# Attention and two expert layers on one core: tail logits placed among the first expert tile's products, record loads reordered, one scaling moved to GpSimd

### What is the reference?

```python
# 1. chunked attention: 8 batches x 8 heads, 576 positions in chunks of 64, head size 64
scores = scale * (q_c @ k_c^T);  attn = softmax(scores);  x = (attn @ v_c) as rows, 4608 x 512
# 2. dense layer, 512 -> 2048 -> 512
r = np.maximum(x @ w_in, 0.0);  x = (s * (r * r) + b) @ w_out
# 3. routed layer: 8 experts, 512 -> 1024 -> 512, one expert for each row with x @ w_skip > 0
out = x.copy()
e_idx = np.argmax(xc @ w_gate, axis=1);  gate_w = softmax(xc @ w_gate)[e_idx]
h = np.maximum(xc[mask] @ w1[e], 0.0);  y[mask] = gate_w[mask, None] * (h @ w2[e])
out[do_compute] = xc + y
```

### What does the change do?

The tail logits' three groups of eight products, one group for each 128 rows, are now each preceded by one of the four steps of the first expert tile's `up`. `rank` of the last tile moves from ahead of the last step of that `up` to behind the first step of the second `up`, and writes to a PSUM bank of its own (y_ps[1]). Tiles 0 and 1 are written out, and in them tile 1's first transposes and products stand a little otherwise; the rows of tile 2 are turned later, between tile 1's `down` products. SyncE's queue loads the records of the third tile as soon as the last records are stored, ahead of the wait for the bounds, and those of the fourth tile ahead of two loads of weights. GpSimd gathers tile 2 without waiting for the bounds. VectorE makes the bounds in two pieces with other work between them. At the start, GpSimd scales the sixth chunk too, and TensorE makes the first step of the dense tile's `into_h` ahead of that chunk's transposes.

```diff
@@ -211,8 +211,8 @@
         first_av = [bank[:, 0:4 * CHUNK] for bank in (av_ps, y_ps[1])]
 
         logits_ps = s_ps[:, 0:SUB * (E + 1)]
-        rank_ps = t_ps[:, 2 * P:2 * P + SUB * E]
-        total_ps = t_ps[:, 2 * P + SUB * E:2 * P + SUB * E + E]
+        rank_ps, tail_rank_ps = (bank[:, 2 * P:2 * P + SUB * E] for bank in (t_ps, y_ps[1]))
+        total_ps, tail_total_ps = (bank[:, 2 * P + SUB * E:2 * P + SUB * E + E] for bank in (t_ps, y_ps[1]))
 
 
         zeros_ready = sem("zeros_ready")
@@ -489,18 +489,22 @@
             for j in range(4, EXPERT_JOBS - 1):
                 load_weights(sp, SOON, j)
 
+            sp.wait_ge(records_out, 16 * SUB * TILES)
+            load_records(2, P)
             sp.wait_ge(bounds_ready, 1)
             first_end = sp.value_load(bounds[0:1, 1:2], min_val=3, max_val=N // P + E)
             second_end = sp.value_load(bounds[0:1, 2:3], min_val=4, max_val=N // P + E)
-            sp.wait_ge(records_out, 16 * SUB * TILES)
-            with sp.Fori(2, first_end) as t:
-                load_records(t, t * P - P)
+            with sp.If(first_end > 3):
+                with sp.Fori(3, first_end) as t:
+                    load_records(t, t * P - P)
+            load_records(first_end, REGION + P)
             sp.wait_ge(soon_done[1], EXPERT_JOBS - 1)
             load_weights(sp, SOON, 0)
             sp.wait_ge(soon_done[1], EXPERT_JOBS)
             load_weights(sp, SOON, 1)
-            with sp.Fori(0, second_end - first_end) as t:
-                load_records(first_end + t, REGION + P + t * P)
+            with sp.If(second_end > first_end + 1):
+                with sp.Fori(1, second_end - first_end) as t:
+                    load_records(first_end + t, REGION + P + t * P)
             with sp.Fori(2, E) as e:
                 lo = sp.value_load(bounds[0:1, bass.ds(e, 1)], min_val=2, max_val=N // P + E)
                 hi = sp.value_load(bounds[0:1, bass.ds(e + 1, 1)], min_val=3, max_val=N // P + E)
@@ -601,7 +605,7 @@
                                    ALU.subtract).then_inc(early_done, 1)
 
             for step in range(CPT + 2):
-                if step < CPT - 1:
+                if step < CPT:
                     first_normalise(step)
                 if step >= 2:
                     split_half(step - 2)
@@ -637,9 +641,11 @@
             gather(16, TILES - 1)
             gather(32, TILES - 1)
             send_records(TILES - 1)
+            gather(48, TILES)
+            scatter(48)
             pool.wait_ge(bounds_ready, 1)
             last = pool.value_load(bounds[0:1, E + 2:E + 3], min_val=64, max_val=16 * (N // P + E + 2))
-            with pool.Fori(48, last, 16) as count:
+            with pool.Fori(64, last, 16) as count:
                 gather(count, TILES)
                 scatter(count)
             scatter(last)
@@ -741,17 +747,17 @@
                     if f == FT - 1:
                         mm.then_inc(x2_done, 1)
 
-            def rank(r):
+            def rank(r, ranks=rank_ps, totals=total_ps):
 
                 pe.wait_ge(chosen_done, r + 1)
                 ch = [chosen[:, t, :] for t in range(SUB)]
                 for t in range(SUB):
-                    col = rank_ps[:, t * E:(t + 1) * E]
+                    col = ranks[:, t * E:(t + 1) * E]
                     pe.matmul(col, before[:, :], ch[t], start=True, stop=t == 0)
                     for earlier in range(t):
                         pe.matmul(col, ones[:, :], ch[earlier], start=False, stop=earlier == t - 1)
                 for t in range(SUB):
-                    mm = pe.matmul(total_ps, ones[:, :], ch[t], start=t == 0, stop=t == SUB - 1)
+                    mm = pe.matmul(totals, ones[:, :], ch[t], start=t == 0, stop=t == SUB - 1)
                 mm.then_inc(ranked, 1)
 
             def tile(i, z, attend, route):
@@ -800,8 +806,9 @@
             first_attention("C", CPT - 2)
             warm(2)
             first_attention("D", CPT - 2)
+            into_h(0, 0, 0, range(1), end=FIRST_PART)
             first_attention("C", CPT - 1)
-            into_h(0, 0, 0, range(KT // 2), end=FIRST_PART)
+            into_h(0, 0, 0, range(1, KT // 2), end=FIRST_PART)
             first_attention("D", CPT - 1)
             into_h(0, 0, 0, range(KT // 2, KT), end=FIRST_PART)
             warm(1)
@@ -814,8 +821,8 @@
             ht_ps = [s_ps, av_ps]
 
             def turn_rows(k):
-                if isinstance(k, int):
-                    pe.wait_ge(route_step, ROUTE_STEPS * (TILES - 2 + min(k, 1)) + RANKS_READ)
+                if isinstance(k, int) and k == 0:
+                    pe.wait_ge(route_step, ROUTE_STEPS * (TILES - 2) + RANKS_READ)
                 pe.wait_ge(rows_in, 16 * k + 16)
                 for kt in range(KT):
                     mm = pe.transpose(t_ps[:, kt * P:(kt + 1) * P], x_rows[:, kt * P:(kt + 1) * P], ident[:, :])
@@ -894,20 +901,45 @@
                 for kt in range(KT):
                     mm = pe.transpose(y_ps[t][:, kt * P:(kt + 1) * P], x2_sb[:, t, kt * P:(kt + 1) * P], ident[:, :])
                 mm.then_inc(tail_turned, 1)
+            weights_by(0, EXPERT_JOBS // 4)
             pe.wait_ge(cols_in, 16)
+            pe.wait_ge(xl_done, 1)
             for t in range(SUB):
+                up(1, 0, range(t, t + 1))
                 pe.wait_ge(tail_kept, t + 1)
                 for kt in range(KT):
                     mm = pe.matmul(logits_ps[:, t * (E + 1):(t + 1) * (E + 1)], tail_x[:, t, kt, :], gate_cols[:, kt, :],
                                    start=kt == 0, stop=kt == KT - 1)
             mm.then_inc(tail_done, 1)
-            weights_by(0, EXPERT_JOBS // 4)
-            pe.wait_ge(xl_done, 1)
-            up(1, 0, range(KT - 1))
-            rank(TILES - 1)
-            up(1, 0, range(KT - 1, KT))
-            expert_tile(0, 0, 1, 0, True)
-            expert_tile(1, 1, 0, 1)
+            up(1, 0, range(SUB, KT))
+            weights_by(0, EXPERT_JOBS // 2)
+            up(1, 1, range(1))
+            rank(TILES - 1, tail_rank_ps, tail_total_ps)
+            turn_h(0, 0)
+            up(1, 1, range(1, KT))
+            turn_rows(1)
+            weights_by(0, EXPERT_JOBS)
+            pe.wait_ge(hl_done, 1)
+            pe.wait_ge(y_ready, 32)
+            down(1, range(ET // 2))
+            turn_h(0, 1)
+            weights_by(1, EXPERT_JOBS // 4)
+            first_half(1, 0)
+            pe.wait_ge(hl_done, 2)
+            down(1, range(ET // 2, ET))
+            turn_h(1, 0)
+            weights_by(1, EXPERT_JOBS // 2)
+            up(0, 1)
+            weights_by(1, EXPERT_JOBS)
+            pe.wait_ge(hl_done, 3)
+            pe.wait_ge(y_ready, 48)
+            down(0, range(ET // 4))
+            turn_rows(2)
+            down(0, range(ET // 4, ET // 2))
+            turn_h(1, 1)
+            first_half(2, 1)
+            pe.wait_ge(hl_done, 4)
+            down(0, range(ET // 2, ET))
             pe.wait_ge(bounds_ready, 1)
 
             def expert(e, par, more):
@@ -1108,15 +1140,15 @@
                 act.wait_ge(tail_turned, t + 1)
                 keep(tail_x[:, t, :, :], y_ps[t][:, :]).then_inc(tail_kept, 1)
             split2(0, 1, EXPERT_JOBS - 1)
+            split2(1, 0, EXPERT_JOBS - 2)
             route_exp(TILES - 1)
             relu2(0, 0)
             hi_of_h(0, 0)
+            split2(1, 0, EXPERT_JOBS - 1)
             relu2(0, 1)
             hi_of_x(1)
             copy_next(1)
-            split2(1, 0, EXPERT_JOBS - 2)
             hi_of_h(0, 1)
-            split2(1, 0, EXPERT_JOBS - 1)
             relu2(1, 0)
             ends = []
             expert_tile(1, 1, 0, False, False, ends=ends)
@@ -1184,11 +1216,6 @@
                     if c >= 1:
                         dve.wait_ge(probs_done, c)
                     dve.reciprocal(row_inv[:, :], row_sum_eps[:, :]).then_inc(inv_done, 1)
-                    if c == CPT - 1:
-                        dve.wait_ge(inv_done, c + 1)
-                        inv = row_inv[:, :].unsqueeze(2).broadcast_to([P, 4, CHUNK])
-                        dve.tensor_tensor(probs[:, c % 2, :, :], probs[:, c % 2, :, :], inv,
-                                          ALU.mult).then_inc(probs_done, 1)
                 if stage == "D":
                     hi, lo = (w[:, 0, :, c * CHUNK:(c + 1) * CHUNK] for w in (TH1, TL1))
                     dve.wait_ge(x_hi, c + 1)
@@ -1258,7 +1285,7 @@
                 dve.tensor_tensor(chosen[:, :, :], onehot[:, :, :], per_token(active[:, :]), ALU.mult).then_inc(chosen_done, 1)
                 step(7, dve.tensor_scalar(far[:, :], active[:, :], -FAR, FAR, ALU.mult, ALU.add))
 
-            def route_b(r):
+            def route_b(r, ranks=rank_ps, totals=total_ps):
 
                 def step(n, ins):
                     ins.then_inc(route_step, 1)
@@ -1273,11 +1300,11 @@
                 step(11, dve.tensor_copy(record[:, :, 0], token_f[:, :]))
                 dve.wait_ge(ranked, r + 1)
```

(56 more changed lines are left out.)

### Where does the old version spend its time?

One profiled execution on the slowest core, in us unless ns is written; L12 is line 12 of the kernel. 1 busy time (PEld: TensorE's weight loads), 2 busy tenths in 40 slices (PEclk: granted clock), 3 DMA queues, 4 the chain that ended last, 5 costly groups with the idle time before them and its releaser, 6 DMA issues.

```text
span 1329.7 us, 20965 instructions
## 1 busy us (share of the span) xinstructions
PE 1321.7 (99%) x7058; PEld 1168.2 (88%) x7058; DVE 919.8 (69%) x2112; ACT 766.9 (58%) x1867; POOL 310.5 (23%) x273
## 2 busy tenths in 40 slices
PE   8999999999999999999999999999999999999999
PEld 7989989999998999999999999988788878888887
DVE  5877879688787968778796878867639772322232
ACT  5986757576675757667575756645538652222222
POOL 5542222121222212131221212111111111111111
PEclk9999999999999999999999999999899999999999
DMA  7531303031130312112130312143719641111110
GB/s 290 176 109 41 99 29 99 22 106 37 42 98 28 100 32 96 36 53 87 33 105 23 97 35 70 46 143 72 253 57 324 240 145 48 41 46 40 47 39 27
DMA packets 61579, 116.81 MB, mean 88 GB/s; under 512 B 11848, under 2 KB 20296, under 8 KB 61360
## 3 DMA queue, kind: packets, MB, share of 16 engines
q1 hardware_dynamic: 44496, 81.11, 18.8%
q10 hardware_dynamic: 10880, 20.97, 4.5%
q0 software_dynamic: 6112, 13.56, 3.2%
HBM read 91.28 MB, written 27.08 MB: 89 GB/s over the span
## 4 chain that ended last, share of the span: by engine, by line
PE 96%; DVE 2%; ACT 1%; issue 0%; POOL 0%; DVEq 0%; ACTq 0%
PE h_ps L724 30%; PE y_ps L739 29%; PE h_ps L835 13%; PE y_ps L849 13%; PE av_ps L705 3%; PE s_ps L689 3%; PE t_ps L696 1%; PE t_ps L821 1%; PE s_ps L843 1%; PE av_ps L843 1%; DVE weights_lo L1201 0%; DVE g_lo L1216 0%; PE h_ps L653 0%; PE s_ps L901 0%; ACT soft L948 0%
## 5 line engine op out<-in xcount | busy, mean ns | idle before, releaser
L1237 DVE CUSTOM_DVE_ANT_0 products<-scratch,wide 128x512 f32<-128x512 f32 x297 | 287.2, 967 | 7.8
L724 PE MATMUL h_ps<-rows_t_hi,weights_lo 128*128 128x384 f32 (+1 forms) x772 | 261.0, 338 | 0.0
L724 PE MATMUL h_ps<-rows_t_hi,weights_hi 128*128 128x384 f32 (+1 forms) x772 | 260.2, 337 | 0.0
L724 PE MATMUL h_ps<-rows_t_lo,weights_hi 128*128 128x384 f32 (+1 forms) x772 | 259.0, 335 | 0.0
L1000 ACT ACTIVATE scratch<-h_ps 128x384 f32<-128x384 f32 x192 | 94.4, 492 | 283.2 <-PE h_ps L724 281.1
L739 PE MATMUL y_ps<-weights_hi,g_lo 128*128 128x512 f32 x576 | 228.1, 396 | 0.9 <-DVE g_lo L1216 0.9
L739 PE MATMUL y_ps<-weights_lo,g_hi 128*128 128x512 f32 x576 | 226.5, 393 | 0.0
L739 PE MATMUL y_ps<-weights_hi,g_hi 128*128 128x512 f32 x576 | 226.0, 392 | 0.0
L1216 DVE TENSOR_TENSOR g_lo<-scratch,g_hi 128x384 fp32r<-128x384 f32 x192 | 119.9, 625 | 81.7 <-ACT g_hi L931 79.3
L547 POOL TENSOR_TENSOR qk_lo<-qk_raw,qk_hi 128x768 fp32r<-128x768 f32 x66 | 124.9, 1892 | 134.7 <-ACT qk_hi L931 134.7
L724 PEld LDWEIGHTS h_ps<-rows_t_hi,weights_lo 128*128 128x128 f32 x772 | 145.1, 188 | 11.9 <-DVE rows_t_lo L1165 4.5
(11 more groups left out here) (177 smaller groups left out, 2407.4 us busy)
## 6 DMA issues: line engine op xcount, KB each, us to landing
qk_raw<-in_qk SPq DMA_DIRECT2D x66, 384.0 KB, 3.0
expert_raw<-in_w ACTq DMA_DIRECT2D x25, 512.0 KB, 5.9
expert_raw<-in_w SPq DMA_DIRECT2D x21, 512.0 KB, 5.3
out<-scratch SPq DMA_DIRECT2D x12, 768.0 KB, 3.8
x_rows<-scratch SPq DMA_DIRECT2D x12, 768.0 KB, 6.0
v_raw<-in_v SPq DMA_DIRECT2D x66, 128.0 KB, 2.0
scratch<-in_w ACTq DMA_DIRECT2D x15, 512.0 KB, 5.6
wide<-in_w_out SPq DMA_DIRECT2D x7, 512.0 KB, 4.5
```

What stands on the lines that cost most here:

```text
L724: mm = pe.matmul(h_ps[f % 2][:, begin:end], w[:, f // PAIR, kt, fs], x[:, z, kt, begin:end], start=kt == 0 and n == 0, stop=kt == KT - 1 a ...
L1237: dve.tensor_tensor_reduce(products[:, :], x2_sb[:, t, :], gate_w[:, e, :], 1.0, 0.0, ALU.mult, ALU.add, logits[:, t, e:e + 1]).then_inc(d ...
```

### What were the times without the change?

| | before |
|---|---|
| time, median of 3 (lowest to highest) | 1331.51 us (1330.63 to 1332.04) |
| profiled execution: its time, its span | 1331.49 us, 1329.7 us |
| granted TensorE clock, mean of the span | 0.997 |
| TensorE busy | 1321.7 us, 99% |
| VectorE, ScalarE, GpSimd busy | 919.8, 766.9, 310.5 us |

### What was predicted before the run?

TensorE, busy 99% of the span, was taken to bound the kernel, so gains come from idle or low-clock stretches. Start 0.7 + waits 1.6 + clock 3.0 - 0.6 = 4.7 us off: 1326.8 us, range 1325.0 to 1329.8.

### What happened to the run time?

Run time stayed within half a per cent, down by 0.3%.

| | before | after |
|---|---|---|
| median (lowest to highest) | 1331.08 us (1329.74 to 1332.1), 8 executions | 1327.02 us (1326.7 to 1328.17), 8 executions |
| profiled execution: its time, its span | 1331.49 us, 1329.7 us | 1326.89 us, 1325.1 us |
| granted TensorE clock, mean of the span | 0.997 | 1.000 |

What follows compares the result with a forecast made beforehand.

Steps and rivals of the forecast that it cites:

- The start: At the start, GpSimd instead of VectorE scales the sixth chunk, ending most of TensorE's 1.02 us idle: 0.7 us off.
- Filling the two waits at the tail: At the tail, products of the first and second `up` fill TensorE's 0.90 and 0.69 us waits: 1.6 us off.
- The nine wide products at the low clock: Behind the tail logits, nine wide products took 4.04 us at the 1.2 GHz level; clock staying up gives 2.0 us.
- The narrow products: The 24 tail logits, 3.98 us before, were expected to gain about 1.0 us from the clock staying up.
- switching between wide and narrow and for a wait of `rank`: At the tail, wide/narrow switches and `rank`'s short wait for the route, nine small VectorE steps: 0.6 us allowed against the gain.
- off TensorE's path: Records' loads and gathers were said not to hold TensorE; their earlier start should keep it so; no us given.
- the lead of 4 us: TensorE was expected to run some 4 us ahead, with the earlier records' loads and gathers still off its path.
- The rival that was named: Tail clock falls anyway, over `up` products at 0.22 us each, eating the idle gains: 1332 us; chance within 0.2%: 0.17.

### Why the forecast of 4.7 us off was right, and what it had wrong

**What was forecast and measured.** The forecast was 1326.8 us, 4.7 us below 1331.51 us. The median after is 1327.02 us: 4.06 us below the median of the kernel before in the same comparison, and 4.6 us below the median of all 70 executions of that kernel in the later comparisons (1331.6 us); the spans of the two profiles differ by 4.6 us too.

**The main cause.** TensorE no longer falls to half its clock at the tail, and its idle time there fell from 1.59 us (two waits) to 0.56 us. The kernel before made 24 narrow gate products (9 columns) in one block, behind an idle gap of 0.90 us, and TensorE's granted clock fell from the 2.4 GHz level to the 1.2 GHz level during them, 1.4 us behind their start, and stayed there over the nine wide products behind them: 0.78 over 942 to 951 us, with wide products 0.45 us each instead of 0.23. With three wide products of the first expert tile ahead of every eight narrow ones, the clock stayed at 1.00. That this is the cause was shown both ways. With the logits put back into one block ahead of the wide products, and all else of the change kept, the clock was below 1.000 in 10 of 10 executions and the time 1329.41 us. With useless wide products put ahead of and between the narrow ones of the kernel before, it was 1.000 in 10 of 10. The kernel before shows the price by itself: of 70 executions on three chips, 50 had a mean clock of 0.997 and a median of 1331.9 us, and 6 had 1.000 and a median of 1329.6 us. So in the kernel before the clock is worth about 2.3 us, half of the gain; at the same clock of 1.000 the kernel after is still 2.5 us faster (1327.0 beside 1329.6 us), by the filled waits, the start and cheaper narrow products. The Trainium skill says in "TensorE: Matmul & The Clock Gate", Part 1, that in the three kernels measured there the throttle was only seen at half and at full rate, 1.2 and 2.4 GHz; this trace agrees, with wide products 0.43 or 0.23 us apart and hardly anything between.

**The terms of the sum.**
- The start was forecast at 0.7 us, by scaling the sixth chunk on GpSimd. TensorE's first product of the dense layer's second half starts 0.61 us earlier in the profile (27.39 instead of 28.00 us), 0.58 us with the start's edits alone. Right, though by medians alone it could not be told from nothing (ratio 0.9983 to 1.0002).
- Filling the two waits at the tail was forecast to give 1.6 us. The 0.90 us ahead of the logits became 0.20 us, and the 0.69 us for the relu went: 1.4 us.
- The nine wide products at the low clock were forecast to give 2.0 us. They took 4.04 us, and nine at 0.23 us are 2.07 us: right.
- The narrow products were forecast to give 1.0 us, a figure for which the forecast shows no working, and gave 1.59 us (3.98 to 2.39 us). This term was too small.
- Against these, 0.6 us were set aside for switching between wide and narrow and for a wait of `rank`. The nine wide products among the narrow ones take 2.54 instead of 2.07 us, and `rank` waits 0.36 us for the route (eight VectorE steps behind the logits, not nine as the forecast says): 0.8 us. This term was too small as well.
- A loss was not in the sum: in tile 1, with the third tile's rows turned in the middle of `down`, the chain is 0.3 us longer (12.66 instead of 12.34 us from the transposes of tile 1 to those of tile 2).

From the turning of the first expert rows to the first `down`, TensorE needs 12.09 us instead of 16.32 us: 4.2 us where 4.0 us were forecast. Less the 0.3 us, and with the start's 0.6 us, these are the 4.6 us of the spans. That the sum came within 0.1 us of it is luck in part: the terms that were too small stand on both sides and nearly cancel.

**The step that was wrong though the time was right.** The forecast called the loads of the records and the gathers off TensorE's path, and expected this to last with TensorE some 4 us ahead. In the kernel before they were off it by only 1.2 us: the third tile's gathered rows landed at 970.0 us and TensorE turned them at 971.11 us. So without the new order the lead of 4 us would have met them. With the interleaving put into the kernel before and nothing reordered, the time was 1332.46 us (ratio 1.0007, 0.9998 to 1.0017): TensorE waited 1.5 us for those rows, 1.1 us for the route's flags and 0.9 us for a low part. With the kernel after and only the third tile's records loaded behind the bounds again, it was 1332.14 and, in a second build with one wait of ScalarE moved, 1331.76 us (ratio 1.0005, 0.9995 to 1.0014). There the load went out 2.9 us later, the gather fell among two loads of weights, and TensorE waited 2.5 us. In 17 of the 20 executions of these two builds the clock was lower as well; at the second build's median that is 1.7 us more (1332.0 beside 1330.3 us). One profile shows such a fall, but at the start, behind 2.85 us of idle time there; where it fell in the others is not shown. The two parts are not alike: the interleaving gives nothing without the order, while the change without the interleaving still gave 2.2 us (1329.41 us, ratio 0.9972 to 0.9991), its start, order of records and later waits together.

**Why the kernel before gains by the clock and not by the interleaving** is an estimate from these rows. It may gain the 1.2 us of slack and what the last logit ends earlier. At the high clock a block of 24 narrow products took 2.82 instead of 3.98 us, 1.2 us earlier: 2.3 us in sum, as its executions at 1.000 show. With wide products among them the last logit ends 0.2 us later than before, which leaves 0.9 us; the profile gained 0.8 us up to the third tile.

**What shortened that chain.** From the last narrow product to the turning of the gathered rows it took 20.5 us with the old order and at most 17.1 us with the new one. By the profiles 1.2 us come from VectorE, which no longer splits 1024 columns of weights (1.23 us) between the halves of the route. The rest is in the transfers. With the old order the load that waits for the last scatter of records went out 5.2 us behind that scatter's start (4.8 us in the kernel before), with the new one 3.9 us. The gather took 4.1 us with the old order, where one load of weights had been issued 2.3 us ahead of it and another followed 0.3 us behind, 5.3 us where two such loads were issued within half a us of it, and 2.9 to 3.3 us in five kernels with the new order, 2.9 us in the kernel after, where they come 3.4 us behind it. For the gather the weights' place is thus a likely reason with three cases behind it; for the scatter it is only argued. The fourth tile's records, and GpSimd's gather without the bounds, were not tried alone.

**The rival that was named.** The way to no gain that the forecast named was that the clock falls all the same. It did not in any of 8 executions. The forecast gave two reasons, the wide products between the narrow ones and the filled gap. With the gap filled and the narrow products left in one block, the clock fell in two of seven, some 3.5 us behind the start of the block, and the median was 1327.96 us (ratio 0.9967, where the whole change has 0.9969): five of seven executions kept the whole gain. Filling the gap, with wide products ahead of the block, thus does most of it, and spreading the narrow ones makes it safe.

### What carries over to other kernels?

Where TensorE is 99% busy, look for stretches with narrow products: if the granted clock falls there, fill the idle gap ahead of them and put independent wide products between them, and judge by executions at either clock, not by one. Before counting such a gain, follow the longest chain that starts at the accelerated stretch (here logits, route, scatter, load, gather) and compare its length with the work that TensorE has left until it needs the result; that slack is what bounds the gain. A small transfer that a chain waits for belongs ahead of any wait that it doesn't need (that wait took back the whole gain here), and, as gathers of 2.9, 4.1 and 5.3 us suggest, ahead of bulk loads.

### What did the runs show of the hardware?

The same program had its clock fall in 64 of 70 executions and not in 6, so the fall depends on something that changes from one execution to the next, and one profile tells too little of it. An indirect gather of 128 rows of 2 KB landed in 3.4 us at the median of the kernel after, by the list of its transfers (tiles, queue, operation, count, us to landing):

```profile
wide<-x_rows,idx POOLq DMA_INDIRECT x31, 3.4
```

The 31 gathers took 2.2 to 7.9 us. One took 5.3 us among two loads of weights of 512 KB, in the kernel with the third tile's records behind the bounds, and one 7.8 us amid the stores and loads of the tail, in the kernel with `rank` a step later. The Trainium skill gives about 2 us fixed and bytes / 436e3 for a transfer issued by GpSimd ("DMA: Bandwidth & Descriptors", Anatomy of one DMA). For these 256 KB that is an estimate of 2.6 us; the trace does not agree, with 3.4 us at the median, and the measurement decides.
